# Dense layer: one ScalarE part moved a step earlier, two VectorE parts moved a step later

### What is the reference?

```python
def _moe2_ref(x, w_gate, w_val, w_out, rms_g):          # x: 1536 x 512, w_gate and w_val: 512 x 1536, w_out: 1536 x 512
    rms = np.sqrt(np.mean(x * x, axis=-1, keepdims=True) + 1e-06)
    xn = x / rms * rms_g
    g = xn @ w_gate
    silu = g * (1.0 / (1.0 + np.exp(-g)))
    val = xn @ w_val
    return (silu * val @ w_out).astype(np.float32)
```

### Which lines change?

On ScalarE the part of the output weights for step 0 is made ahead of the loop, and in step n that for step n + 1. On VectorE the low part of the gate and value weights is made in step n for step n + 2 in place of n + 3 (the one for step 2 no longer ahead of the loop), and the rests of the columns one step later than before. The instructions and buffers are the same.

```diff
+            part_of_output(0)                      # ScalarE
             for n in range(STEPS):
                 act.wait_ge(gp_ready, n + 1)
                 if n >= 2:
                     act.wait_ge(sv_ready, n - 1)
                 nc.scalar.activation(silu[n % 2][:, :], gp[n % 2], ACT.Silu, scale=SHARE).then_inc(silu_ready, 1)
-                part_of_output(n)
+                if n + 1 < STEPS:
+                    part_of_output(n + 1)
                 act.wait_ge(sv_ready, n + 1)
...
-            part_of_weights(2)                     # VectorE, ahead of the loop
...
             for n in range(STEPS):                 # VectorE
                 gate_and_value(n)
-                if n + PART_AHEAD < STEPS:
-                    part_of_weights(n + PART_AHEAD)
-                if n in COLUMNS_AT:
-                    i = COLUMNS_AT.index(n)
+                if n + PART_AHEAD - 1 < STEPS:
+                    part_of_weights(n + PART_AHEAD - 1)
+                if n - 1 in COLUMNS_AT:
+                    i = COLUMNS_AT.index(n - 1)
                     part_of_columns(1 + i // KD, i % KD)
```

### Where does the old version spend its time?

The page is one execution under the profiler, slowest core; times in us unless marked ns, Lnnn a source line. Parts: engine busy times, 40 slices in busy tenths (PEclk is TensorE's granted clock), DMA queues, the critical chain, the costliest instruction groups (busy, mean ns, idle before and its releaser), DMA issues.

```text
span 661.5 us, 14274 instructions
## 1 busy us (share of the span) xinstructions
PE 568.4 (86%) x5880; PEld 456.3 (69%) x5892; DVE 412.5 (62%) x693; ACT 337.3 (51%) x569; POOL 378.8 (57%) x239
## 2 busy tenths in 40 slices
PE   1789999999999766999999996498788799969995
PEld 0256667666667665999999995276666587758873
DVE  5778888888887584344444566655564555555552
ACT  1256556556556523755556775544544544444443
POOL 5187777787788759899998982021212421224224
PEclk9999999999999968999999999689999899999999
DMA  5975865866659527986777899200000100001001
GB/s 149 267 153 147 212 122 148 211 129 153 147 112 345 209 109 191 284 310 255 256 255 260 290 305 383 104 0 1 1 1 0 64 0 1 0 1 64 1 0 64
DMA packets 59872, 94.34 MB, mean 143 GB/s; under 512 B 30432, under 2 KB 35104, under 8 KB 58784
## 3 DMA queue, kind: packets, MB, share of 16 engines
q1 hardware_dynamic: 57888, 87.12, 45.1%
q0 software_dynamic: 1920, 6.31, 2.5%
HBM read 76.98 MB, written 6.30 MB: 126 GB/s over the span
## 4 chain that ended last, share of the span: by engine, by line
PE 50%; DVE 19%; issue 13%; ACT 7%; POOL 5%; DMA 3%; SPq 1%; DVEq 0%; POOLq 0%; ACTq 0%
PE psum L891 5%; PE psum L899 5%; PE psum L626 4%; PE psum L820 3%; PE psum L822 3%; PE psum L821 3%; PE psum L842 3%; PE psum L844 3%; PE psum L843 3%; ACT parts L1103 3%; DVE psum L1248 2%; PE psum L640 2%; PE psum L926 2%; PE psum L641 2%; PE psum L927 2%
## 5 line engine op out<-in xcount | busy, mean ns | idle before, releaser
L1673 POOL TENSOR_TENSOR s_rest<-gv,s_high 128x512 fp32r<-128x512 f32 x36 | 46.6, 1293 | 192.5 <-ACT s_high L1170 192.4
L1589 POOL TENSOR_TENSOR probs_lo<-probs 128x768 bf16<-128x768 f32 x80 | 119.3, 1499 | 56.6 <-ACT probs L1010 56.1
L1611 POOL TENSOR_TENSOR low<-ring 128x2048 bf16<-128x2048 f32 x39 | 139.1, 3601 | 8.8 <-DMA ring<-in_moe_w 8.8
L1010 ACT ACTIVATE probs<-psum 128x384 f32<-128x384 f32 x192 | 92.6, 489 | 73.8 <-PE psum L641 71.2
L1248 DVE TENSOR_REDUCE psum<-psum 128x1 f32<-128x768 f32 x96 | 88.6, 960 | 16.6 <-PE psum L626 15.9
L891 PE MATMUL psum<-cols_high,parts 128*128 128x512 f32 x288 | 79.9, 400 | 19.5 <-issue 17.1
L1479 DVE SCALAR_TENSOR_TENSOR parts<-parts,ring 128x1024 fp32r<-128x1024 f32 x36 | 53.9, 1496 | 54.4 <-ACT parts L1103 54.4
L891 PEld LDWEIGHTS psum<-cols_high,parts 128*128 128x128 f32 x288 | 53.1, 190 | 37.9 <-issue 27.5
L1038 ACT ACTIVATE hT<-psum 128x512 bf16<-128x512 f32 x80 | 47.4, 598 | 50.0 <-PE psum L822 50.0
L842 PE MATMUL psum<-hT,ring 128*128 128x0 bf16 x320 | 67.7, 236 | 5.4 <-issue 2.1
L1443 DVE SCALAR_TENSOR_TENSOR hT<-psum,hT 128x512 bf16<-128x512 f32 x80 | 53.7, 689 | 29.5 <-ACT hT L1038 28.5
(11 more groups left out here) (217 smaller groups left out, 1437.3 us busy)
## 6 DMA issues: line engine op xcount, KB each, us to landing
ring<-in_moe_w SPq DMA_DIRECT2D x20, 2048.0 KB, 8.6
pair_in<-in_qk SPq DMA_DIRECT2D x8, 1152.0 KB, 5.6
head<-in_qk SPq DMA_DIRECT2D x16, 384.0 KB
head<-in_qk SPq DMA_DIRECT2D x32, 192.0 KB, 6.1
head<-pair_in SPq DMA_DIRECT2D x32, 192.0 KB, 3.1
value<-in_v SPq DMA_DIRECT2D x16, 192.0 KB, 6.3
ring<-in_moe_w_gate SPq DMA_DIRECT2D x4, 768.0 KB, 10.5
ring<-in_moe_w_val SPq DMA_DIRECT2D x4, 768.0 KB, 11.2
```

The source lines that it names most:

```text
L1010: nc.scalar.activation(probs[h % 2][:, t, half * HALF:(half + 1) * HALF], bank(ST_BANK + n % 2)[:, 0:HALF], ACT.Exp, scale=SCALE).then_inc ...
L1589: G.tensor_tensor(probs_lo[par][:, t, :], probs[par][:, t, :], probs_up[par][:, t, :], ALU.subtract)\
L1611: G.tensor_tensor(half_of(lower, k, side), half_of(whole, k, side), half_of(high, k, side), ALU.subtract)\
```

### What were the times without the change?

| what | value |
| --- | --- |
| median of 3 runs | 664.11 us |
| the profiled execution's own time | 663.4 us |
| its span | 661.5 us |
| TensorE busy (matmul) | 568.4 us, 86% |
| VectorE busy | 412.5 us, 62% |
| ScalarE busy | 337.3 us, 51% |
| GpSimd busy | 378.8 us, 57% |

### Did it help?

Run time went down by 4.9%.

The kernel after takes 631.52 us, the median of 4 runs (629.59 to 633.17); beside it the kernel before took 663.75 us (662.78 to 667.16). The ratio is 0.9506, 95% interval 0.9485 to 0.9528: 32 us less.

The account below looks back on a forecast made before the run. The prediction took a 6.23 us loop of VectorE and ScalarE as the bound, giving way to TensorE's 5.44 us step. It summed to about 31 us off, 664 to 633 us, range 626 to 643.

Parts of the forecast that it names:

- The limit before: Steady dense stage: VectorE and ScalarE handing work to and fro set the 6.23 us step, not TensorE.
- The new period: Steady dense stage: TensorE's unhindered step of 24 matmuls, 5.44 us, should become the period.
- the start of TensorE's last step: End of the dense stage: TensorE would begin its last step at 612.1 us in place of about 643.
- The tail: After TensorE's last step begins: its own products, short before because TensorE was waiting, would cost 3 to 4 us more.
- The stops at the rounds: Start of the two later rounds: the stop should shrink but not vanish; no size given.
- The counter-case: Dense stage: denser TensorE loses clock, 0.79 granted, 6.9 us a step, about 686 us; chance of slower 0.02.
- both handovers: Loop between VectorE and ScalarE: output part and weights' low part, 0.62 and 1.05 us of ScalarE work plus waits, leave it.

### Why was the prediction right?

**The main cause.** Before, a step of the dense stage lasted as long as a loop between VectorE and ScalarE, 6.23 us; the change cut two stops out of that loop, it became shorter than TensorE's own 5.44 us of matmuls, and TensorE set the step from then on. With 4 of TensorE's 24 matmuls a step left out, the kernel before took 664.3 us against 662.9, no difference, while the kernel after fell from 631.5 to 601.0 us. The forecast of 633 us rested on this exchange of limits.

**The limit before was read right.** The prediction took the loop of the two engines for the limit and not TensorE. VectorE stopped twice in each of 33 steps for ScalarE, 95.9 us in all, though both engines had much idle time. The trap in this profile is a stretch near the end of the kernel before (columns: stretch, length, then busy us and count of TensorE, its weight loads, VectorE, ScalarE and GpSimd, granted clock, DMA share, GB/s):

```profile
595.00:645.00 50.00, 48.90 (x206) 39.53 (x207) 27.68 (x33) 23.36 (x36) 14.27 (x12) 0.97 0.06 21
```

TensorE was busy for 48.90 of 50 us, and yet the gate products came only every 6.23 us: it had stopped for 4.5 us at the start of the round and was working off that lag, with steps that start at 609.21, 614.65 and 620.09, 5.44 us apart. Once it had caught up it waited again: its last steps start at 631.10, 637.33 and 643.56, 6.23 us apart. An engine can be busy all through a stretch and still not set the pace. The Trainium skill says in "Perfetto Trace Analysis", section "Identifying the Most-Contended Engine", that matmul busy share is no good measure of how near TensorE is to its limit, and points to the arithmetic done as a share of the peak and to the busy share of weight loads instead. In this stretch both mislead as well. Weight loads are busy for 79% (39.53 of 50 us), near the 83% from 520 to 595 us in the kernel after (62.10 of 75), where TensorE does set the pace; and the matmuls come to 4.1 a us (206 in 50), near the 4.4 there (333 in 75).

**The new period was right.** The prediction took TensorE's unhindered step, 5.44 us, as the new period. The 33 intervals between gate products from step 2 on are 5.43 to 5.48 us. It put the start of TensorE's last step at 612.1 us; it was 611.63.

**The tail was wrong, and the sum left it out.** The prediction put 3 to 4 us on for the end, where TensorE's products would take longer than before. Its 31 us, though, are the whole distance from about 643 to 612.1, the starts of TensorE's last step; with the tail taken off they would be 27 to 28, and the forecast 636 to 637 us, still within its range of 626 to 643. No such term was due. From the start of that step to the end of the span it took about 18 us before (from 643.56) and 16 after (from 611.63). The last value product, which came 5.6 us behind that start before (at 649.14), came 3.8 behind it after (at 615.40), and what followed took 12.4 us in both. So the forecast came within 2 us of the result partly by luck: it left out a term of its own that would have been wrong. A look at VectorE alone suggests such a term, for its last two steps took 10.9 us in place of 6.3, as it had no lag behind TensorE left to work off; but those 4.6 us lie within the 31.9 us between the first and the last gate product and come on top of nothing.

**The stops at the rounds vanished, against the prediction that they would shrink but stay.** Before, TensorE waited twice for ScalarE to copy four output tiles, 9.1 us in all; after, not at all. Before, the first copies began at 518.65 us, when TensorE had already stood still for over 3 us of a stop that ended at 519.46. After, the second ones began at 563.21 us, and TensorE came to their first tile at 566.14. The stops had cost the kernel little, though: the gate products of the two round starts stood 7.10 us apart in place of 6.23, since TensorE could make up its lag.

**The clock did not fall.** The counter-case was a granted clock of 0.79 under denser work, 686 us. From 520 to 595 us it was 1.00 after, the full 2.4 GHz, against 0.98 before. The clock was lost where TensorE had stood still and not where it was dense: in the kernel before, after the two stops of 4.5 us at the rounds, it was 0.57 from 519 to 523 us and 0.51 from 595 to 598, near the lower level of 1.2 GHz, and matmuls started 0.43 us apart in place of 0.23.

**What the prediction did not see: either half would have done nearly all of it.** It counted both handovers, 0.62 and 1.05 us of ScalarE's work with their waits, as if both had to leave the loop. With the ScalarE part of the change alone the kernel took 635.0 us, its loop 5.11 us; with the VectorE part alone 632.4 us, its loop 4.25. Each is below 5.44, and what lies below that is slack, not time. Even the eight steps that also make columns (parts of the later rounds' input), 5.95 us of VectorE in the second of these, hardly cost anything, since VectorE fell behind within the buffers and caught up at 4.25.

### What carries over to other kernels?

When two engines wait for each other in turn, add up one lap of the loop and compare it with the work of the engine that ought to be the limit; a cut is worth the distance between the two and no more, and the smallest cut that brings the lap below is enough. To see whether an engine that looks busy is the limit, take a sixth of its work away: if the time stays, it is not. Make a part at least one step before the engine that needs it comes to it, so that neither engine stops on the other.

### What did the runs show of the hardware that had not been expected?

VectorE's rest of a column took 0.74 us in every step before and 1.78 us after, at unchanged work. In the timeline of the kernel after, with the rows of TensorE and ScalarE left out:

```profile
447.37 1.22 DVE L1481 SCALAR_TENSOR_TENSOR parts<-parts,ring 128x1024 fp32r<-128x1024 f32 x1
...
448.19 1.53 POOL L1674 TENSOR_TENSOR s_rest<-gv,s_high 128x512 fp32r<-128x512 f32 x1 [3.91 <-ACT s_high L1172]
448.50 1.78 DVE L1491 SCALAR_TENSOR_TENSOR y_rest<-y,gain,cols_high 128x512 fp32r<-128x512 f32 x1
...
450.29 0.69 DVE L1539 TENSOR_TENSOR gv<-psum,y 128x512 f32<-128x512 f32 x1
```

The two engines took turns. GpSimd's rest of the hidden values, 1.29 us in the kernel before, is 1.53 here, where VectorE's weights part runs until 448.59 us; the column's rest ends at 450.28 (448.50 + 1.78), 0.56 us after GpSimd has finished at 449.72. The other side gained: the weights' part fell from 1.47 us, where it had begun beside GpSimd, to 1.22, now that it starts first. The Trainium skill says in "SBUF — State Buffer", section "Who interferes with whom", that a VectorE instruction with two SBUF inputs shares a read interface with a GpSimd instruction that reads SBUF, and that the one that starts first holds it while the other blocks; the rows agree. In the last two steps after, where VectorE makes no weights part, GpSimd's rest took 1.29 us again. With the VectorE part of the change alone the column's rest took 1.78 us too, and with the ScalarE part alone 0.74. No run here took GpSimd's instruction away to prove the cause. Moving an instruction thus went with a microsecond more in its duration, and the profile shows it as busy time, not as a wait. It cost nothing, because the column steps still took VectorE no longer than TensorE's 5.44 us (4.83 where four matmuls of a step were left out).
